# Order of small TensorE products in the attention slots of a fused attention and feed-forward kernel

## The edit

In `multiply` the two transposes of the keys move from the front of the slot to its end, and their last one now gives `levels_done`. The level products and those of the blocks of 8 no longer alternate the head with the block (`crossed`), but take for each block head 0 and then head 1. In `values` the state products read all 112 partitions instead of a head's own 48, and come pair by pair behind the products with the values instead of behind all four of these.

```diff
-                for q in range(2):
-                    nc.tensor.transpose(banks[:, 0, 2 * C + ROWS * q:2 * C + ROWS * q + ROWS], rk[0:ROWS, b, 1, 2 * j + q],
-                                              ident[0:ROWS, 0:ROWS])
                 for e, (h, m) in enumerate(LEVELS):
                     k = min(h, 32)
-                    blocks = [(x, lo) for x in range(m) for lo in range(0, h, k)]
                     for q in range(2):
                         p = 2 * j + q
-                        for (x, lo), a in crossed(blocks):
+                        for x, lo in ((x, lo) for x in range(m) for lo in range(0, h, k)):
+                            for a in range(2):
                                 ... (the same matmul)
                 for q in range(2):
                     p = 2 * j + q
-                    for x, a in crossed(range(4)):
+                    for x, a in ((x, a) for x in range(4) for a in range(2)):
                         ... (the same matmul)
+                for q in range(2):
+                    ins = nc.tensor.transpose(banks[:, 0, 2 * C + ROWS * q:2 * C + ROWS * q + ROWS], rk[0:ROWS, b, 1, 2 * j + q],
+                                              ident[0:ROWS, 0:ROWS])
                 ins.then_inc(S["levels_done"], 1)
...
-                heads = [(2 * j + q, C * q, a) for q in range(2) for a in range(2)]
-                for p, lo, a in heads:
-                    rows = slice(HOFF * a, HOFF * a + HD)
-                    ins = nc.tensor.matmul(y[rows, lo:lo + C], v_sb[:, par, p, HD * a:HD * a + HD],
-                                           a_sb[:, par, 2 * p + a], start=first or lo == 0, stop=first)
-                for p, lo, a in () if first else heads:
-                    rows = slice(HOFF * a, HOFF * a + HD)
-                    ins = nc.tensor.matmul(y[rows, lo:lo + C], state[rows, PAIRS * b + p, HD * a:HD * a + HD],
-                                           rk[rows, b, 0, p], start=False, stop=lo > 0)
+                for q in range(2):
+                    p = 2 * j + q
+                    for a in range(2):
+                        rows = slice(HOFF * a, HOFF * a + HD)
+                        ins = nc.tensor.matmul(y[rows, C * q:C * q + C], v_sb[:, par, p, HD * a:HD * a + HD],
+                                               a_sb[:, par, 2 * p + a], start=True, stop=first)
+                    if not first:
+                        for a in range(2):
+                            rows = slice(HOFF * a, HOFF * a + HD)
+                            ins = nc.tensor.matmul(y[rows, C * q:C * q + C],
+                                                   state[0:ROWS, PAIRS * b + p, HD * a:HD * a + HD],
+                                                   rk[0:ROWS, b, 0, p], start=False, stop=True)
...
-def crossed(blocks):
-    pairs = list(zip(blocks[0::2], blocks[1::2]))
-    straight = [step for x, y in pairs for step in ((x, 0), (y, 1))]
-    return straight + [step for x, y in pairs for step in ((y, 0), (x, 1))]
```

More of the change, by code:

```diff
@@ L877, in multiply @@
                     need(pe, S["s_updated"], gr + BATCH * PAIRS // 2)
-                for q in range(2):
-                    nc.tensor.transpose(banks[:, 0, 2 * C + ROWS * q:2 * C + ROWS * q + ROWS], rk[0:ROWS, b, 1, 2 * j + q],
-                                              ident[0:ROWS, 0:ROWS])
                 for e, (h, m) in enumerate(LEVELS):
                     k = min(h, 32)
-                    blocks = [(x, lo) for x in range(m) for lo in range(0, h, k)]
                     for q in range(2):
                         p = 2 * j + q
-                        for (x, lo), a in crossed(blocks):
-                            rows = slice(HOFF * a, HOFF * a + HD)
[L888 to L892, removed]
+                        for x, lo in ((x, lo) for x in range(m) for lo in range(0, h, k)):
+                            for a in range(2):
+                                rows = slice(HOFF * a, HOFF * a + HD)
+                                at = 2 * h * x + lo
+                                nc.tensor.matmul(
+                                    banks[at:at + k, a, C * q + 2 * h * x + h:C * q + 2 * h * x + 2 * h],
+                                    e_rk[rows, par, e, 1, p, h * x + lo:h * x + lo + k],
+                                    e_rk[rows, par, e, 0, p, h * x:h * x + h], start=True, stop=True)
                 for q in range(2):
                     p = 2 * j + q
-                    for x, a in crossed(range(4)):
+                    for x, a in ((x, a) for x in range(4) for a in range(2)):
                         block = slice(32 * x, 32 * x + 32)
@@ L898, in multiply @@
                         r8 = e8[rows, par, 0, p, block].rearrange("p (g two h) -> p g two h", two=2, h=BLK)[:, :, 0]
-                        ins = nc.tensor.matmul(banks[block, a, C * q + 32 * x:C * q + 32 * x + 2 * BLK],
+                        nc.tensor.matmul(banks[block, a, C * q + 32 * x:C * q + 32 * x + 2 * BLK],
                                                e8[rows, par, 1, p, block], r8, start=True, stop=True)
+                for q in range(2):
+                    ins = nc.tensor.transpose(banks[:, 0, 2 * C + ROWS * q:2 * C + ROWS * q + ROWS], rk[0:ROWS, b, 1, 2 * j + q],
+                                              ident[0:ROWS, 0:ROWS])
                 ins.then_inc(S["levels_done"], 1)
```

## What the kernel has to compute

```python
for t in range(S):
    kt, vt, rt, wt = k[:, :, t], v[:, :, t], r[:, :, t], w[:, :, t]
    cur = einsum('bhd,bhe->bhde', u[None] * kt, vt)
    y[:, :, t] = einsum('bhd,bhde->bhe', rt, state + cur)
    state = wt[:, :, :, None] * state + einsum('bhd,bhe->bhde', kt, vt)
x = y.transpose(0, 2, 1, 3).reshape(B * S, H * D)          # 3072 x 384
h = x @ w_in;  x = where(h > 0, h, exp(min(h, 0)) - 1) @ w_out    # 384 -> 2048 -> 384
h = x @ w2_in; return (h * sigmoid(h)) @ w2_out
```

## Where the time went without the edit

| what | before |
|---|---|
| median of 3 runs | 1018.03 us (1015.38 to 1022.52) |
| profiled execution, its time | 1017.1 us |
| its span in the trace | 1015.1 us |
| TensorE busy | 955.9 us (94%) |
| TensorE weight loads busy | 767.5 us (76%) |
| VectorE busy | 567.2 us (56%) |
| ScalarE busy | 507.2 us (50%) |
| GpSimd busy | 229.8 us (23%) |

### Its profile

The page is one execution under the profiler, slowest core; times in us unless marked ns, Lnnn a source line. Parts: engine busy times, 40 slices in busy tenths (PEclk is TensorE's granted clock), DMA queues, the critical chain, the costliest instruction groups (busy, mean ns, idle before and its releaser), DMA issues.

```text
span 1015.1 us, 24581 instructions
## 1 busy us (share of the span) xinstructions
PE 955.9 (94%) x9296; PEld 767.5 (76%) x9296; DVE 567.2 (56%) x1058; ACT 507.2 (50%) x1414; POOL 229.8 (23%) x166
## 2 busy tenths in 40 slices
PE   3754799999999999999999999999999999999998
PEld 2533577777777777777778888888888888888887
DVE  7992677776787777668643334343343343433433
ACT  3863456665675676567655455443232332422322
POOL 3791653333415233341000012430000000000000
PEclk9755899999999999999999999999999999999999
DMA  9653323342343334234201302311010010010000
GB/s 264 195 134 94 111 71 90 75 125 70 88 112 96 89 77 123 56 83 118 39 13 36 109 24 85 93 63 63 1 43 20 0 62 0 0 62 0 31 1 32
DMA packets 66629, 72.28 MB, mean 71 GB/s; under 512 B 32608, under 2 KB 47328, under 8 KB 65120
## 3 DMA queue, kind: packets, MB, share of 16 engines
q1 hardware_dynamic: 55408, 61.76, 21.6%
q10 hardware_dynamic: 11120, 9.14, 3.2%
HBM read 55.93 MB, written 14.94 MB: 70 GB/s over the span
## 4 chain that ended last, share of the span: by engine, by line
PE 88%; DVE 5%; SPq 3%; DMA 2%; issue 1%; POOL 1%; ACT 0%; POOLq 0%; ACTq 0%
PE acc_ps L977 14%; PE acc_ps L981 13%; PE acc_ps L979 13%; PE h_ps L959 13%; PE h_ps L961 13%; PE h_ps L960 13%; PE a_ps L889 3%; PE a_ps L934 2%; SPq L231 2%; DVE rk L556 2%; PE a_ps L930 2%; PE a_ps L899 1%; PE a_ps L913 1%; DVE coef L503 1%; PE a_ps L879 1%
## 5 line engine op out<-in xcount | busy, mean ns | idle before, releaser
L959 PE MATMUL h_ps<-x_hi,win_hi 128*128 128x512 f32 x576 | 227.3, 395 | 11.9 <-DVE x_lo L599 8.9
L619 DVE TENSOR_TENSOR g_lo<-h_ps,g_hi 128x512 fp32r<-128x512 f32 x192 | 132.2, 688 | 189.5 <-ACT g_hi L785 189.5
L977 PE MATMUL acc_ps<-g_hi,wout_hi 128*128 128x512 f32 x576 | 233.0, 405 | 0.0
L785 ACT CAST g_hi<-h_ps 128x512 fp32r<-128x512 f32 x192 | 112.7, 587 | 233.4 <-PE acc_ps L981 208.7
L961 PE MATMUL h_ps<-x_hi,win_lo 128*128 128x512 f32 x576 | 226.5, 393 | 0.0
L960 PE MATMUL h_ps<-x_lo,win_hi 128*128 128x512 f32 x576 | 226.1, 393 | 0.0
L981 PE MATMUL acc_ps<-g_hi,wout_lo 128*128 128x512 f32 x576 | 225.2, 391 | 0.0
L979 PE MATMUL acc_ps<-g_lo,wout_hi 128*128 128x512 f32 x576 | 224.7, 390 | 0.0
L959 PEld LDWEIGHTS h_ps<-x_hi,win_hi 128*128 128x128 f32 x576 | 109.5, 190 | 36.9 <-issue 14.1
L977 PEld LDWEIGHTS acc_ps<-g_hi,wout_hi 128*128 128x128 f32 x576 | 108.0, 187 | 28.2 <-issue 6.5
L612 DVE TENSOR_TENSOR h_ps<-h_ps,g 128x512 f32<-128x512 f32 x96 | 67.1, 699 | 109.4 <-ACT g L776 109.2
(11 more groups left out here) (104 smaller groups left out, 931.2 us busy)
## 6 DMA issues: line engine op xcount, KB each, us to landing
nat<-nat_dram SPq DMA_DIRECT2D x11, 1152.0 KB, 7.4
rk<-dt_dram SPq DMA_DIRECT2D x48, 192.0 KB, 4.1
stage<-wt_dram SPq DMA_DIRECT2D x17, 384.0 KB, 3.1
a_sb<-coef_dram SPq DMA_DIRECT2D x384, 2.0 KB
wb<-dt_dram SPq DMA_DIRECT2D x48, 96.0 KB, 3.7
v_sb<-v_dram SPq DMA_DIRECT2D x24, 192.0 KB, 4.1
z_dram<-ys SPq DMA_DIRECT2D x6, 768.0 KB, 4.2
xn<-z_dram SPq DMA_DIRECT2D x6, 768.0 KB, 5.3
```

Of the source, the lines that this page charges most:

```text
L619: nc.vector.tensor_tensor(g_lo[:, f % 2], h_ps[f % 2][:], g_hi[:, f % 2].bitcast(F32), ALU.subtract).then_inc(S["g_lo_ready"], 1)
L785: nc.scalar.copy(g_hi[:, f % 2], h_ps[f % 2][:]).then_inc(S["g_hi_ready"], 1)
L959: nc.tensor.matmul(h_ps[f % 2][:], win_hi[:, p, c, cols], x_hi[:, c], start=(c == 0), stop=False)
L977: nc.tensor.matmul(acc_ps[m][:], wout_hi[:, f // 2, f % 2, cols], g_hi[:, f % 2], start=(f == 0), stop=False)
```

## Measured

Faster: a run takes 0.58% less time than it did.

| what | before | after |
|---|---|---|
| median, timed together (13 runs each) | 1017.26 us | 1012.13 us |
| ratio, 95% interval | | 0.9942 (0.9931 to 0.9954) |
| profiled execution, its time | 1017.1 us | 1011.98 us |
| its span | 1015.1 us | 1010.0 us |
| TensorE busy | 955.9 us | 949.1 us |

The kernel became faster by 0.6% by the ratio, and by 5.1 us (0.5%) by the medians, as by the spans.

What follows compares the result with a forecast made beforehand. The prediction took TensorE, always busy at full clock in these slots, as the bound. From 1018 us it subtracted 4.4 us for the values slots and about nothing for the levels slots: 1013.6, say 1014 us, range 1009 to 1034.

Steps and rivals of the forecast that it cites:

- A change of shape costs about 0.11 us, and one goes in each of 40 values slots: 4.4 us: Values slots: the break between products with the values and with the state, estimated at 0.11 us, goes 40 times: 4.4 us less.
- the 0.053 us that the prediction gives a single record: Values slot: single records start 0.053 us apart, so eight make 0.43 of the 0.54 us, leaving 0.11 us.
- 112 rows cost no rate: State products in values slots: reading 112 rows instead of 48 keeps their rate, so no time is added.
- The transposes exchange two changes of shape and give about nothing: Levels slot: moving the transposes behind swaps the order of two shape changes, keeps their number: about nothing.
- TensorE is always busy, so everything moves the end one for one: Linear attention slots between the first network's products: TensorE always busy at full clock, so slot changes move the end equally.
- nothing changes from 500 us on: End of the kernel: from 500 us on the change has no effect.
- The strongest other side: neighbours in the same output columns can't overlap, 22 us lost: Level products: straight order makes three steps of two, 0.46 us more in 48 levels slots, 22 us; chance about one in four.

## Review

### Why the prediction was right, and where its sum was off

A values slot is the small work of `keys_values` and `values`, a levels slot that of `multiply`; each is timed from the start of the last large product of `up` ahead of it to the start of the second large product of `down` behind it. The shape of the array is the rows and columns that a product uses.

The main cause of the result: the state products on 112 partitions need no change of the array's shape behind the products with the values, and that takes 0.13 us out of each values slot, while TensorE sets the pace. With this one edit the kernel took 1015.18 us against 1018.13 us of the kernel before (ratio 0.9975, 0.9961 to 0.9988), and a values slot fell from 1.98 to 1.85 us. The second cause is the place of the transposes: with them behind the level products a levels slot takes 1.85 us instead of 1.89 us (medians), and that edit alone gave 1015.36 us (0.9978, 0.9967 to 0.9989). With these two edits and all orders as before, the kernel took 1011.31 us (0.9935, 0.9919 to 0.9952), as fast as the whole change (1012.13 us, 0.9942, 0.9931 to 0.9954).

Point by point:

- *A change of shape costs about 0.11 us, and one goes in each of 40 values slots: 4.4 us.* Right, a little small: it costs 0.13 us. The records of these products start in pairs 0.10 us apart, so the 0.053 us that the prediction gives a single record is a mean. In the single records of the values slot that the prediction read, the first state pair starts 0.20 us behind the last pair with the values, and the next state pair 0.14 us later: 0.10 us and 0.04 us too much, and the prediction's 0.11 us holds only the first of these. Runs on either side confirm the price: with the products taken pair by pair but on 48 rows, two changes more per slot, a values slot took 2.25 us, 0.27 us more, and the kernel 1026.34 us (1.0085, 1.0067 to 1.0102). The queue of weight loads shows how: within a shape the next weights load ahead of their products, by 0.11 us in one slot; across the change to the state products the loads stopped for 0.18 us, 7.6 us of idle time in 40 slots, and none is left after. The Trainium skill's page "TensorEngine Tiling (Array Packing)", under "Key Properties" of its tiling modes, says that changing the tiling mode drains TensorE; these stops agree, and the page has no figure for them.
- *112 rows cost no rate.* Right: eight records of state products took 302.87 - 302.33 = 0.54 us with a change of shape behind them, where those on 48 rows took 0.57 us.
- *The transposes exchange two changes of shape and give about nothing.* This term was mis-sized: 1.8 us in 32 slots. Most of it is 0.04 to 0.05 us in every slot; the rest lies in the first levels slot of a tile, 2.01 us long four times before and once after. The number of changes did stay. Before, the steps of a levels slot are 0.24 us to the transposes, 0.28 to the level products, 1.04 to `down` and 0.33 to its second product; after, 0.32, 1.04, 0.18 and 0.31. The step that leaves the transposes loses 0.10 us, that which leaves the last product of `up` gains 0.08, and the first step of `down` loses 0.02. What makes these last hundredths was not tried.
- *TensorE is always busy, so everything moves the end one for one, and nothing changes from 500 us on.* The first holds only behind the first slots, and the last slots run to 540 us. At 126 us TensorE waits for VectorE, VectorE for a product from GpSimd, and GpSimd for a load that came no earlier (GpSimd began at 108.03 us before and at 108.41 us after), so what was gained ahead of it was lost: the product that waits started at 125.73 us before and at 126.11 us after. Three of the 40 values slots lie ahead of this wait. What the next slots gained was used up while the clock rose later (granted 0.87 from 129 to 132 us before, 0.56 after). From 172 to 531 us, 32 slots of each kind gave 4.2 + 1.8 us, and the large products gave 0.7 us back. That the sum came out near the measured 5.1 us is in part luck, as two errors cancelled: the levels slots gave more than forecast, the first slots nothing.
- *The strongest other side: neighbours in the same output columns can't overlap, 22 us lost.* It didn't happen. With only the order of blocks and heads changed, the kernel took 1017.68 us (0.9997, 0.9987 to 1.0007), and a levels slot 1.90 us against 1.89 us. Neighbours on opposite row halves, each in its own bank, go as fast here in the same output columns as crossed ones: 1.04 us for the level products in both. With the transposes last the plain order does cost a little, behind the slot: the first large products there took 0.9 us more in 32 slots than with the crossed order, while taking the state products pair by pair gave 0.5 us behind the values slots. The two orders thus nearly cancel in the whole change.

Still open is why the order of the small products shows in the large products behind them; no run tried that. Waits of 0 to 2 us at the start of a later tile come and go between kernels (with the two edits together one of 2.0 us, in the whole change none over 0.1 us), so a gain of half a per cent can be read from the slots more sharply than from one span.

### What to carry to other kernels

Count the changes of array shape (rows and columns in use) along TensorE's queue where it is the bottleneck: here each change between products of 128 and of 48 rows cost 0.13 us, a little more than a pair of records of 128 columns (0.10 us). Where operands were padded with zeros anyway, a product over all rows cost no more here than one over 48 of them (eight records in 0.54 us against 0.57 us), and it kept the shape of its neighbours. Price small products by the starts around them, since busy times of pipelined groups moved the other way here (26.3 to 31.2 us for a shorter slot), and expect early gains to vanish in the next wait for another engine, as those ahead of 126 us did here.

### What the runs showed of the hardware that was not expected

The place of transposes next to other small products matters by 0.04 to 0.05 us a slot even with the number of shape changes kept: two transposes took 0.28 us ahead of the level products and 0.18 us ahead of a large product of their own shape. The crossed order of the 48 small products, in which neighbours share neither rows nor columns, gained nothing over the plain one in its own time: 1.04 us for the level products in both. Where it showed was in the large products behind the slot, 0.9 us less in 32 slots once the transposes stood last.
